# Routing a top-1 expert layer in two groups of token tiles, with the first expert chosen after group one

## What was changed

- Tiles 0 to 7 (group one, `EARLY = 8`) are routed inside the last FFN chunk: choice at unit 7, ranks and counts at 8, one-hots and coefficients at 9, sums of the lists at 10. Tiles 8 to 11 are routed behind the FFN.
- A list has now a column for each expert and block (8 x 12 = 96 columns, token numbers and coefficients apart), so its columns are known before all counts are. Its sums stay open in one PSUM bank (`ps[:, 3]`) from group one to group two. Each gather copies its column out of the list first.
- The expert most chosen in group one comes first. Its weights are loaded in the last chunk into space of FFN weights that were used for the last time, and rounded and split in units 10 to 15; its first 128 rows come from group one's list, in unit 13.
- Behind the FFN the first tile's `up` is put between the matmuls of group two's routing, and its `down` behind them, ahead of the second tile's `up`. Group two's tables stand on VectorE ahead of the first tile's hidden remainder.
- Saving the last four x2 tiles moves to ScalarE alone; their transposes use four PSUM banks instead of two.

```diff
+    EARLY = NU - CT
+            def load_early():
+                sp.wait_ge(star_ready, 1)
+                e = sp.value_load(tab_star[0:1, 0:1], min_val=0, max_val=E - 1)
+                sp.wait_ge(hidden_ready, KF * (NC - 1) + KE)
+                for kd in range(KD):
+                    sp.dma_start(early_w1[:, kd * FE:(kd + 1) * FE], w1_v[e, :, kd, :])\
+                        .then_inc(early_w1_loaded[kd], 16)
...
+            def gather(i, column, rows=N + 1):
+                nc.gpsimd.tensor_copy(tile_tokens[:, i:i + 1], slot_tokens[:, bass.ds(column, 1)]).then_inc(in_copied, 1)
...
+            gather(0, pool.value_load(tab_star[0:1, 1:2], min_val=0, max_val=(E - 1) * NU), EARLY * P)
+            pool.wait_ge(bases_ready, 1)
+            column = column_of(1)
...
+            pool.wait_ge(slots_ready, 2)
+            pool.wait_ge(xe_ready, 1)
+            gather(1, column)
...
+                if c == NC - 1:
+                    if ft == 7:
+                        choose(0, EARLY)
+                    if ft == 8:
+                        place(0, EARLY, 1)
+                        choose_first_expert()
+                    if ft == 9:
+                        token_parts(0, EARLY, 1)
+                        coefficients(0, EARLY, 1)
+                        coef_parts(0, EARLY, 1)
+                    if ft == 11:
+                        save_tokens(1)
+                    if ft == 14:
+                        rows_lo(0, 2)
+                    for j in early_parts(ft)[0]:
+                        early_w1_rest(j)
+                    for j in early_parts(ft)[1]:
+                        early_w2_rest(j)
+            for u in range(EARLY, NU, 2):
+                x2_rows_t(u)
+            for u in range(EARLY, NU):
+                top(u)
+            choose(EARLY, NU)
+            place(EARLY, NU, 2)
+            token_parts(EARLY, NU, 2)
...
+            save_tokens(2)
...
+            coefficients(EARLY, NU, 2)
+            coef_parts(EARLY, NU, 2)
...
+            hidden_lo(0, 0)
...
+            save_coefs()
...
+            def sum_slots(u0, u1, which, n):
+                for u in range(u0, u1):
+                    last = nc.tensor.matmul(ps[:, 3, which.start * E * NU:which.stop * E * NU], row_onehot[:, u - u0, :],
+                                            slot_parts[:, u - u0, which, :].rearrange("p w c -> p (w c)"),
+                                            start=(u == 0), stop=(u == NU - 1), skip_group_check=True)
+                return last
...
+                if c == NC - 1 and ft == 10:
+                    pe.wait_ge(coef_parts_ready, 1)
+                    pe.wait_ge(star_ready, 1)
+                    sum_slots(0, EARLY, slice(0, 2), 1).then_inc(slots_summed, 1)
+                if c == NC - 1 and ft == 13:
+                    rows_transpose(0, 2)
...
+            for u in range(EARLY):
+                rank_after(u, EARLY, NU, u == 0)
+            for u in range(EARLY):
+                count(u, NU)
+            pe.wait_ge(onehot_ready, 2)
+            rank_within(EARLY, NU, False)
...
+            up_half(0, 0, 0, 0, 4)
+            pe.wait_ge(parts_ready, 2)
+            sum_slots(EARLY, NU, slice(0, 1), 2).then_inc(slots_summed, 1)
+            up_half(0, 1, 0, 0, 5)
+            pe.wait_ge(logits_saved, NU)
+            hidden_transpose(0, 0)
+            down_half(0, 0, 0, 0)
+            rows_transpose(1)
+            down_half(0, 1, 0, 0)
+            pe.wait_ge(coef_parts_ready, 2)
+            sum_slots(EARLY, NU, slice(1, 2), 2).then_inc(coefs_summed, 1)
```

## What the kernel has to compute

```python
def _moe2_ref(x, w_gate, w_output_gate, w1, w2):   # x: 1536 x 512, E = 8
    logits = x @ w_gate
    e_idx = np.argmax(logits, axis=1)
    probs = np.exp(logits - logits.max(-1, keepdims=True))
    probs /= probs.sum(-1, keepdims=True) + 1e-09
    gate_w = probs[np.arange(N), e_idx]
    eom = 1.0 / (1.0 + np.exp(-(x @ w_output_gate)))
    out = np.zeros((N, D), dtype=np.float32)
    for e in range(E):
        mask = e_idx == e
        if not mask.any():
            continue
        h = np.maximum(x[mask] @ w1[e], 0.0)
        out[mask] = gate_w[mask, None] * eom[mask, e, None] * (h @ w2[e])
    return out
```

## The kernel as it stood

| what | value |
|---|---|
| time, median of 3 runs | 769.06 us (768.84 to 769.83) |
| the profiled execution's own time | 769.57 us |
| its span | 767.7 us |
| TensorE busy (PE) | 724.2 us, 94% |
| VectorE busy (DVE) | 451.6 us, 59% |
| ScalarE busy (ACT) | 336.9 us, 44% |
| GpSimd busy (POOL) | 131.8 us, 17% |
| mean granted TensorE clock | 0.98 |

### Profiler output for the unedited kernel

The page is one execution under the profiler, slowest core; times in us unless marked ns, Lnnn a source line. Parts: engine busy times, 40 slices in busy tenths (PEclk is TensorE's granted clock), DMA queues, the critical chain, the costliest instruction groups (busy, mean ns, idle before and its releaser), DMA issues.

```text
span 767.7 us, 11537 instructions
## 1 busy us (share of the span) xinstructions
PE 724.2 (94%) x3868; PEld 621.7 (81%) x3869; DVE 451.6 (59%) x950; ACT 336.9 (44%) x635; POOL 131.8 (17%) x145
## 2 busy tenths in 40 slices
PE   4999999999999899999999999999838999999995
PEld 4899999999999878888888888888726878888884
DVE  6999999999999745454344434333474583222221
ACT  4787878877887733333212222222223371211110
POOL 4334333443343000000000000000021211111111
PEclk9999999999999999999999999999858999999998
DMA  7455455564453120001200010000136550111111
GB/s 169 106 138 156 134 132 138 141 172 129 112 148 98 65 76 1 1 0 45 67 1 0 1 56 0 1 2 0 56 126 244 191 208 29 43 42 43 42 43 43
DMA packets 37534, 61.34 MB, mean 80 GB/s; under 512 B 5903, under 2 KB 17887, under 8 KB 37472
## 3 DMA queue, kind: packets, MB, share of 16 engines
q1 hardware_dynamic: 34832, 52.80, 23.7%
q0 software_dynamic: 2400, 7.34, 2.9%
q10 hardware_dynamic: 240, 0.39, 0.2%
HBM read 38.18 MB, written 9.96 MB: 63 GB/s over the span
## 4 chain that ended last, share of the span: by engine, by line
PE 85%; DVE 6%; DMA 3%; issue 2%; SPq 2%; ACT 1%; DVEq 0%; ACTq 0%; POOL 0%; POOLq 0%
PE ps L1210 51%; PE ps L1265 8%; PE ps L1280 7%; PE ps L1252 4%; PE ps L1253 4%; PE ps L1294 3%; PE ps L1230 2%; PE ps L1401 1%; DVE w_sb L949 1%; PE ps L1487 1%; DMA kq_lo<-kq_hi 1%; DMA w_raw<-in_moe_w 1%; DVE neg_max L708 1%; PE ps L1463 1%; PE ps L1390 1%
## 5 line engine op out<-in xcount | busy, mean ns | idle before, releaser
L1210 PE MATMUL ps<-x_parts,w_in_hi 128*128 128x512 f32 x384 | 118.4, 390 | 0.0
L785 DVE TENSOR_TENSOR g_sb<-g_sb 128x512 f32<-128x512 f32 x48 | 33.2, 692 | 142.2 <-ACT g_sb L1090 142.2
L1026 ACT ACTIVATE probs<-ps,row_bias,row_scale 128x768 f32<-128x768 f32 x96 | 95.3, 993 | 21.2 <-DVE row_bias L714 21.0
L1038 ACT ACTIVATE pt_hi<-ps 128x384 fp32r<-128x384 f32 x192 | 84.5, 491 | 32.7 <-PE ps L1265 31.0
L723 DVE TENSOR_TENSOR pt_lo<-ps,pt_hi 128x384 fp32r<-128x384 f32 x192 | 97.1, 547 | 0.8 <-ACT pt_hi L1038 0.8
L708 DVE TENSOR_REDUCE neg_max<-ps 128x1 f32<-128x768 f32 x96 | 91.4, 952 | 9.8 <-PE ps L1253 9.6
L1090 ACT ACTIVATE g_sb<-ps 128x512 f32<-128x512 f32 x48 | 28.7, 598 | 151.3 <-PE ps L1210 151.3
L1265 PE MATMUL ps<-ident,probs 128*128 128x128 f32 x576 | 83.9, 281 | 2.0 <-DVE pt_lo L723 2.0
L1210 PEld LDWEIGHTS ps<-x_parts,w_in_hi 128*128 128x128 f32 x384 | 72.0, 188 | 14.9
L1265 PEld LDWEIGHTS ps<-ident,probs 128*128 128x128 f32 x576 | 64.9, 141 | 20.6 <-issue 14.7
L1210 PE MATMUL ps<-w_out_hi,g_hi 128*128 128x512 f32 x192 | 76.8, 400 | 1.5 <-DVE g_lo L793 1.5
(11 more groups left out here) (177 smaller groups left out, 1213.1 us busy)
## 6 DMA issues: line engine op xcount, KB each, us to landing
w_raw<-in_moe_w SPq DMA_DIRECT2D x12, 1024.0 KB, 7.3
w_in_raw<-in_moe_w_in SPq DMA_DIRECT2D x16, 256.0 KB, 3.1
w_out_raw<-in_moe_w_out SPq DMA_DIRECT2D x16, 256.0 KB, 3.2
kq_raw<-in_q SPq DMA_DIRECT2D x16, 192.0 KB, 3.8
v_nat<-in_v SPq DMA_DIRECT2D x16, 192.0 KB, 3.4
x_pairs<-x_pair SPq DMA_DIRECT2D x8, 384.0 KB, 2.4
x_rows<-x_sb SPq DMA_DIRECT2D x12, 256.0 KB, 2.0
kq_raw<-in_k SPq DMA_DIRECT2D x15, 192.0 KB, 3.8
```

Of the source, the lines that this page charges most:

```text
L785: nc.vector.tensor_tensor(g_sb[:, m, :], g_sb[:, m, :], g_sb[:, m, :], ALU.mult).then_inc(g_step, 1)
L1026: nc.scalar.activation(probs[:, m, :].rearrange("p (c n) -> p c n", c=2), banks(2 * m, 2), ACT.Exp, bias=row_bias[:, m:m + 1], scale=row_s ...
L1038: nc.scalar.activation(pt_hi[:, c, a * HT:(a + 1) * HT, x * P:(x + 1) * P], ps[:, 4 + a, 0:HALF].rearrange("p (k n) -> p k n", n=P), ACT.C ...
L1210: ins = nc.tensor.matmul(out, stationary[a], moving[b], start=first and (a, b) == passes[0], stop=last and (a, b) == passes[-1])
```

## Timing with the edit

Run time went down by 1.5%.

| what | before | after |
|---|---|---|
| time, median of 4 runs | 769.16 us (768.84 to 769.83) | 758.11 us (753.55 to 759.79) |
| ratio after / before, 95% interval | | 0.985 (0.9815 to 0.9885) |
| the profiled execution's own time | 769.57 us | 759.27 us |
| its span | 767.7 us | 756.6 us |
| mean granted TensorE clock | 0.98 | 0.989 |

The account below looks back on a forecast made before the run. TensorE bounds the FFN, nothing bounds the hole behind it. Added last-chunk work and shorter serial routing put the second tile's up product's end near 587.3 instead of 600.0, 12.7 us less: 756 us, between 749 and 764.

Parts of the forecast that it names:

- the hole between the FFN and the expert products: From the FFN's end at 547.62 to the first expert product at 577.04: 29.4 us in which no engine is the limit.
- The work moved into the last chunk: In the full last FFN chunk, ranks, wider list sums and a transpose add 4 us on TensorE; the FFN ends at 551.6.
- Transposes, logits and ranks of the last four tiles: Behind the FFN these stay serial: 8 us instead of 9.2, so the first expert product starts near 559.6.
- VectorE's list: Some 50 small operations and waits ahead of the first hidden tile's subtraction: 12 to 13 us, first down product at 572.5.
- the stretch from the first down product to the end of the second tile's up product: Down product 5.6 us from 572.5, about 3.4 before the second up product at 581.5, which ends near 587.3.
- The tiles behind keep their pace: Expert tiles after the second tile's up product run as fast as before, with no further gain or loss.
- The way to be slower that the forecast named: Last chunk: VectorE and ScalarE overrun units, six or more wait 3 us each, ending at 775 us; slower had chance 0.05.

## Review

### Why the prediction was right, and which of its terms were off

**Outcome.** Forecast were 756 us, 12.7 us less, between 749 and 764; measured were 758.11 us, 11.05 less. The direction and the path were right: the hole between the FFN and the expert products shrank, mainly because the first expert's weights are loaded and split ahead of it. The stretch behind the first down product was priced too low.

**The main cause is that the first expert's weights are loaded and split in the last FFN chunk.** With that part alone put back behind the FFN, and the routing in two groups, the early gather and the new order kept, the kernel took 769.21 us where the changed kernel beside it took 758.16: all 11.05 us are gone. Its trace shows the way: with the load behind the FFN VectorE splits the first half of the weights until 566.7, then writes the tables, then splits the second half, so the first up product starts 7.9 us later than in the changed kernel, the first down product 10.1 and the second tile's up product 11.2. In that kernel TensorE waits for the split; in the kernel before, ScalarE also sat idle for 11.6 us until the weights had landed (at 568.46), so there the transfer held too. Load and split were not moved one without the other, so their shares stay open. Routing in two groups and the early gather bring no time of their own in that kernel, which is as slow as the kernel before though it has the faster products of the new memory plan (below); they are what makes it known early which weights to load, and they give the split its place.

**The order of the experts is not the gain.** With the first expert taken by index, so that the tiles come as 3, 1, 10 as before, and still loaded early, the kernel took 757.58 us. A share of some 2 us either way is not excluded.

**The work moved into the last chunk was priced rightly.** Forecast were 4 us; the rows show 3.44 us of ranks, sums and a transpose on TensorE (0.40 + 2.60 + 0.44), and the FFN ends 4.43 us later, 552.05 against 547.62. 0.61 us of that were there when the FFN began (276.62 against 276.01 for the same group of products). The one-hots found room: VectorE was busy for 7.75 of 10 us there and TensorE for all 10.

**Transposes, logits and ranks of the last four tiles took 6.8 us** (552.05 to 558.81), where 8 were forecast and the same work had taken 9.2 before. The first up product starts at 558.81, 0.8 us ahead of the forecast 559.6.

**VectorE's list did hold the first hidden tile, by nearly the forecast.** The forecast put 12 to 13 us of small table operations on VectorE ahead of the remainder (the subtraction) of the first hidden tile. The remainder begins at 570.08, 11.2 us after the ranks; the rounded second half had been ready at 568.97 (568.37 + 0.60). With the remainder ahead of the expert table, and the second tile's rows ahead of the coefficient copy, the kernel's ratio was 0.9822 (0.9807 to 0.9837) beside 0.985 (0.9815 to 0.9885) and 0.987 (0.9846 to 0.9892), and the second tile's up product came 3.2 us earlier after the FFN. What was left there were 3.15 us in which TensorE was idle and waited for no other engine.

**The step that failed is the stretch from the first down product to the end of the second tile's up product.** Forecast were 14.8 us (572.5 to 587.3); the trace has 18.84 (571.04 to 589.88). The clock is the larger part. The first half of the down product took 4.33 us where the second took 2.76, and the second tile's up product 7.31 where one without a gap ahead of it takes 5.49: together 3.4 us. TensorE had been idle for 2.7 and 2.9 us before them, and the granted clock is 0.66 over the first (571.0 to 575.4) and 0.76 over the second (582.6 to 589.8), so part of them passed at 1.2 GHz. The forecast took every product at full clock. Some 0.5 of these 3.4 us are the start after a gap itself: in the kernel with the experts by index the same two products took 3.01 and 5.75 us at a granted clock of 1.00, after idle gaps of 2.65 and 2.85 us. So nearly the same gaps left the clock low in one execution and at the full level in another. The Trainium skill, TensorE: Matmul & The Clock Gate, "Part 1: The HAM clock gate", has the clock of an idle TensorE at half, and says that the moment at which it rises again varies from run to run. The traces agree that it varies; they show the fall itself late in the gap or just behind it: over the first product the clock is 1.00 until about 572.3, and 0.50 from 572.6 to 575.0.

**Whether this explains the changed kernel's spread from 753.55 to 759.79 us is likely and not shown.** The execution of 753.55 us has a mean granted clock of 0.993, the seven others 0.988 to 0.990; no trace of the fastest one was taken.

**The last down product is another case.** It took 7.37 us (granted clock 0.77) where it took 5.87 (1.00) before, and here the length of the wait goes with it. In every trace where it starts 1.9 us behind the last transposes (the four of the kernel before and its variants, and the one with the experts by index) it takes 5.76 to 5.89 us; in every trace where it starts 2.3 to 2.5 us behind them (the four others of the changed kernel and its variants) it takes 7.37 or 7.38. A line of the kernel before:

```profile
754.22 5.87 PE ps L1210 x24
```

Why the wait is 0.4 us longer no run shows. This product was not in the forecast.

**A second gap was not in the forecast at all.** The third tile's up product starts 2.1 us after the transpose of its rows (590.33 to 592.47); the hidden tile's transposes fill part of this, and TensorE is idle for 1.15 us. Before, the first down product stood between the rows' transpose and this up product and covered the wait; the change moved it ahead.

**"The tiles behind keep their pace" was wrong in the change's favour.** A tile of 24 + 24 products and their transposes takes 12.30 us after (2 x 5.49 + 0.44 + 0.87 = 12.29) and 12.49 before (2 x 5.59 + 0.44 + 0.87): 0.1 us less in each of the 23 groups of products from 598.70 to the last down product, some 2.2 us in all. The cause is a side effect of the new memory plan. With only the one word of last tokens moved away from the front of the expert tiles, the kernel before had 5.49 us too, and a ratio of 0.9981 (0.9967 to 0.9996).

**So the forecast's sum came near the measured one because errors partly cancel.** Up to the end of the second tile's up product the traces are 10.1 us apart (599.99 against 589.88), 2.6 us less than the forecast 12.7. Behind it they come another 1.0 us apart, where nothing was forecast: the faster products and a lost wait of 1.5 us behind splits of weights (TensorE was busy for 18.49 of the 20 us from 620 to 640 before, and for all 20 after) give back about what the third tile's gap and the last down product take, and the stretch behind the last product is 0.6 us shorter (7.05 against 7.61).

**The way to be slower that the forecast named did not come.** It was that VectorE and ScalarE cannot hold routing and splits within a unit of the last chunk, with six units or more waiting 3 us each. TensorE waits for them in the last unit alone, 0.7 us (1.1 us for the load of a stationary operand), and it waits there for as long in the kernel before.

### What to carry to other kernels

Where a stage cannot begin without knowing what to load, ask how much of the input is enough to know one load for certain; here two thirds of the tokens name an expert that has a full tile among them, and its 4 MB leave the critical path. Price the products behind each remaining gap at the low clock as well, and see which product used to cover a latency before moving it. When a stage far from the edit changes its pace, look at the memory plan.

### What the runs showed of the hardware that was not expected

Split products of float32 (128 x 128 against 128 x 512) ran at 5.49 us for 24 where the tiles of the stationary and the streamed operand began a multiple of 1,024 bytes apart in SBUF, at 5.59 us with 32 bytes and at 5.60 us with 64 bytes added to that distance: 1.8% of such a product's time for one misplaced word. (The 128 columns that one product takes out of a tile begin at multiples of 512 bytes.) The address of one operand alone does not explain it: the expert tiles lie at the same address in the kernel before (5.59) and with the word moved away (5.49), and in the FFN of the kernel before weights are streamed from the same part of SBUF at 5.49. The distances between were not tried, and why it is so no run shows; two slots instead of one between rounded part and remainder made no difference (5.59).

The granted clock after nearly the same idle gaps was not the same from one execution to the next, with 2.9 us between the two cases in two products (4.33 and 7.31 us against 3.01 and 5.75).

Where the clock fell, it fell late in the gap or just behind it. In the first trace of the changed kernel TensorE is idle up to 571.04, with a granted clock of 1.00 from 569 to 571; the first matmuls of the down product still run at full speed, and from 572.6 to 575.0 the clock is 0.50. In the gap ahead of the second tile's up product it is 1.00 up to 582.5, and the product starts low at 582.57. Two pairs of matmuls of the first down product, of one shape:

```profile
571.82 0.62 PE L1396 MATMUL ps<-w_sb,h_hi 128*128 128x512 f32 x2
...
572.62 1.05 PE L1396 MATMUL ps<-w_sb,h_hi 128*128 128x512 f32 x2
```
